# An adding transfer for GpSimd's two products, and half a tap moved from VectorE to GpSimd

### Which function is being tuned?

```python
w = softmax(weight_gen, axis=-1)                    # [B, S, 8 heads, 7 taps]
x_unf = x_pad[:, idx, :].reshape(B, S, K, H, group)  # 7 shifted copies of x, group = 24
out = np.einsum('bshk,bskhg->bshg', w, x_unf)
```

### What does the change do?

For every chunk but the last:

- GpSimd's addition of its two products becomes a transfer with addition (`dma_start(..., accum_op=ALU.add)`), which GpSimd issues after its subtraction for the next chunk's weights.
- VectorE makes only the second half of its last tap (tokens 4 to 7). GpSimd makes the first half (`part_product`) and adds to it the first half of VectorE's third product (`ADDED`).
- TensorE leaves those first 6 of the third product's 12 blocks out.
- GpSimd's weight tile holds three taps instead of two, and VectorE makes it before its last tap instead of after it; the sum of weights is placed ahead of the slot sum's gathering.

In the last chunk GpSimd makes half of the last tap and adds nothing. GpSimd's loop over chunks is unrolled.

```diff
+PT = 4
+XP = PT * D // P
+ADDED = 2
...
             def sums(c, par, last):
                 pool_product(c, par, KV, KV + par)
-                if not last:
-                    w_shift(c + 1, 1 - par)
                 pool_product(c, par, KV + 1, KV + 2)
                 if last:
+                    part_product(c, par)
                     return
+                w_shift(c + 1, 1 - par)
                 pool.wait_ge(pool_tap, c + 1)
                 pool.wait_ge(pool_last, c + 1)
-                nc.gpsimd.tensor_tensor(prod[:, KV + par, :], prod[:, KV + par, :], prod[:, KV + 2, :], ALU.add).then_inc(pool_add, 1)
...
+                nc.gpsimd.dma_start(prod[:, KV + par, :], prod[:, KV + 2, :], accum_op=ALU.add).then_inc(pool_add, 16)
+                part_product(c, par)
+                pool.wait_ge(part_tap, c + 1)
+                pool.wait_ge(tap, (KV - 1) * c + ADDED + 1)
+                part = prod[:, KV - 1, 0:PT * D]
+                nc.gpsimd.tensor_tensor(part, part, prod[:, ADDED, 0:PT * D], ALU.add).then_inc(part_add, 1)
...
+            def part_product(c, par):
+                t = K - KV
+                wait_for(pool, term, KV * c)
+                xs = heads(x_raw[:, par, t * D:(t + PT) * D])
+                ws = w_pool[:, par, 0:PT * H, t:t + 1].broadcast_to([P, PT * H, G])
+                nc.gpsimd.tensor_tensor(heads(prod[:, KV - 1, 0:PT * D]), xs, ws, ALU.mult).then_inc(part_tap, 1)
...
                 else:
                     pe.wait_ge(last_tap, c + 1)
-                add_term(c, k, k == 0, k == KV - 1 and final(c))
+                    if final(c):
+                        pe.wait_ge(part_tap, c + 1)
+                    else:
+                        pe.wait_ge(part_add, c + 1)
+                add_term(c, k, k == 0, k == KV - 1 and final(c), XP if k == ADDED and not final(c) else 0)
 
             def pool_term(c, par):
-                pe.wait_ge(pool_add, c + 1)
+                pe.wait_ge(pool_add, 16 * (c + 1))
                 add_term(c, KV + par, False, True)
...
                 wait_for(dve, term, KV * (c - 1) + k + 1)
+                if k == ADDED:
+                    wait_for(dve, part_add, c)
                 t = K - 1 - k
...
+                j = PT if k == KV - 1 else 0
+                xs = x_raw[:, par, (t + j) * D:t * D + JD].rearrange("p (a g) -> p a g", g=G)
...
+                if live(c + 1):
+                    w_sums(c + 1, 1 - par)
                 if live(c - 2) and not drain(c):
                     gather(c - 2, par)
                 if live(c + 1):
-                    w_sums(c + 1, 1 - par)
+                    w_recip(c + 1)
                 if live(c):
                     product(c, par, 3)
                 if live(c + 1):
-                    w_recip(c + 1)
+                    w_norms(c + 1, 1 - par, True)
                 if live(c):
                     product(c, par, 4)
                 if live(c + 1):
-                    w_norms(c + 1, 1 - par)
+                    w_norms(c + 1, 1 - par, False)
```

More of the change, by code:

```diff
@@ L151, in mixed_experts @@
         w_raw, o = at("w_raw", o, [P, 2, JW])
-        w_pool, o = at("w_pool", o, [P, 2, J * H, K - KV])
+        w_pool, o = at("w_pool", o, [P, 2, J * H, K - KV + 1])
         dT, o = at("dT", o, [P, 2, P])
@@ L219, in mixed_experts @@
         pool_tap, pool_last, pool_add = sem("pool_tap"), sem("pool_last"), sem("pool_add")
+        part_tap, part_add = sem("part_tap"), sem("part_add")
         term = sem("term")
@@ L329, in load @@
                 wait_for(sp, pool_last, c - 1)
+                wait_for(sp, part_tap, c - 1)
                 if isinstance(c, int) and c == 0:
@@ L453, in w_shift, with heads @@
                                         ALU.subtract).then_inc(w_sub, 1)
+            def heads(v):
+                return v.rearrange("p (a g) -> p a g", g=G)
             def pool_product(c, par, k, dst):
@@ L457, in pool_product @@
                     pool.wait_ge(x_in[par], 8 * (c - par) + 16)
-                    if isinstance(c, int) and c == 0:
+                    if c == 0:
                         pool.wait_ge(halo_in, 2 * nb * 16)
@@ L462, in pool_product @@
                 else:
-                    wait_for(pool, pool_add, c)
+                    wait_for(pool, pool_add, 16 * c)
                 t = K - 1 - k
-                xs = x_raw[:, par, t * D:t * D + JD].rearrange("p (a g) -> p a g", g=G)
+                xs = heads(x_raw[:, par, t * D:t * D + JD])
                 ws = w_pool[:, par, :, t:t + 1].broadcast_to([P, J * H, G])
-                nc.gpsimd.tensor_tensor(prod[:, dst, :].rearrange("p (a g) -> p a g", g=G), xs, ws, ALU.mult).then_inc(pool_tap if k == KV else pool_last, 1)
+                nc.gpsimd.tensor_tensor(heads(prod[:, dst, :]), xs, ws, ALU.mult).then_inc(pool_tap if k == KV else pool_last, 1)
@@ L485, in _ @@
-            sums(C - 2, 0, False)
-            sums(C - 1, 1, True)
+                nc.gpsimd.dma_start(prod[:, KV + par, :], prod[:, KV + 2, :], accum_op=ALU.add).then_inc(pool_add, 16)
[4 more added lines that the diff above has]
+                nc.gpsimd.tensor_tensor(part, part, prod[:, ADDED, 0:PT * D], ALU.add).then_inc(part_add, 1)
+            for c in range(C):
+                sums(c, c % 2, c == C - 1)
@@ L780, in _, with add_term @@
         def _(pe):
-            def add_term(c, src, first, last):
-                for n in range(XB):
+            def add_term(c, src, first, last, lo=0):
+                for n in range(lo, XB):
                     if first and n % 4 == 0:
@@ L1144, in w_recip, with w_norms @@
                 nc.vector.reciprocal(p_wr, p_wr).then_inc(w_rec, 1)
-            def w_norms(c, par):
+            def w_norms(c, par, pool_taps):
+                e = taps(w_exp[:, par, :], KS)
                 dve.wait_ge(w_rec, c + 1)
[L1148 to L1157, removed]
+                if pool_taps:
+                    wait_for(dve, part_tap, c - 1)
+                    nc.vector.tensor_tensor(w_pool[:, par], e[:, :, 0:K - KV + 1],
+                                            p_wr.unsqueeze(2).broadcast_to([P, J * H, K - KV + 1]), ALU.mult).then_inc(w_two, 1)
+                    return
                 wait_for(dve, last_tap, c)
@@ L1160, in w_norms @@
                                         ALU.mult).then_inc(w_norm, 1)
-                if start:
-                    first_taps()
             def product(c, par, k):
@@ L1170, in product @@
                 wait_for(dve, term, KV * (c - 1) + k + 1)
+                if k == ADDED:
+                    wait_for(dve, part_add, c)
                 t = K - 1 - k
-                xs = x_raw[:, par, t * D:t * D + JD].rearrange("p (a g) -> p a g", g=G)
-                ws = p_w5[:, :, t - (K - KV):t - (K - KV) + 1].broadcast_to([P, J * H, G])
-                nc.vector.tensor_tensor(prod[:, k, :].rearrange("p (a g) -> p a g", g=G), xs, ws, ALU.mult).then_inc(tap if k < KV - 1 else last_tap, 1)
+                j = PT if k == KV - 1 else 0
+                xs = x_raw[:, par, (t + j) * D:t * D + JD].rearrange("p (a g) -> p a g", g=G)
+                ws = p_w5[:, j * H:, t - (K - KV):t - (K - KV) + 1].broadcast_to([P, (J - j) * H, G])
+                nc.vector.tensor_tensor(prod[:, k, j * D:].rearrange("p (a g) -> p a g", g=G), xs, ws, ALU.mult).then_inc(tap if k < KV - 1 else last_tap, 1)
             def chunk_max(c):
@@ L1322, in _ @@
             w_recip(0)
-            w_norms(0, 0)
+            w_norms(0, 0, False)
+            w_norms(0, 0, True)
             chunk_loop(dve, step)
```

### Where does the old version spend its time?

The page is one execution under the profiler, slowest core; times in us unless marked ns, Lnnn a source line. Parts: engine busy times, 40 slices in busy tenths (PEclk is TensorE's granted clock), DMA queues, the critical chain, the costliest instruction groups (busy, mean ns, idle before and its releaser), DMA issues.

```text
span 524.1 us, 12531 instructions
## 1 busy us (share of the span) xinstructions
PE 509.3 (97%) x4064; PEld 472.5 (90%) x4064; DVE 407.0 (78%) x829; ACT 277.6 (53%) x612; POOL 222.2 (42%) x215
## 2 busy tenths in 40 slices
PE   6899999999999999999999999999999999999995
PEld 5799998899999658999999999999999999999995
DVE  6999999999998474877667777677776777767764
ACT  2244444444454353666556665556655566555662
POOL 5997888888874030522111521112511122111220
PEclk9999999999999999999999999999999999999999
DMA  8556667766320676140100341000330000100002
GB/s 266 182 186 184 199 223 227 222 207 203 123 106 2 215 227 183 37 136 39 53 30 30 89 117 55 30 30 31 110 121 30 30 31 32 60 30 30 31 30 68
DMA packets 36107, 55.49 MB, mean 106 GB/s; under 512 B 3180, under 2 KB 28972, under 8 KB 34408
## 3 DMA queue, kind: packets, MB, share of 16 engines
q1 hardware_dynamic: 35952, 54.76, 32.6%
q10 hardware_dynamic: 120, 0.28, 0.2%
HBM read 36.68 MB, written 11.01 MB: 91 GB/s over the span
## 4 chain that ended last, share of the span: by engine, by line
PE 89%; DVE 4%; ACT 2%; issue 1%; DMA 1%; POOL 0%; ACTq 0%; SPq 0%; DVEq 0%; POOLq 0%
PE bank L1036 33%; PE bank L785 20%; PE bank L1038 15%; PE bank L1008 11%; PE bank L816 3%; PE bank L827 3%; PE bank L853 2%; ACT xcT L597 1%; DMA w1e<-in_moe_w 1%; DVE prod L1174 1%; DVE logit L1252 1%; DVE rmx L1248 1%; PE bank L1050 1%; PE bank L841 1%; PE bank L843 1%
## 5 line engine op out<-in xcount | busy, mean ns | idle before, releaser
L1036 PE MATMUL bank<-w2s,h_hi 128*128 128x384 f32 x896 | 266.1, 353 | 0.0
L1038 PE MATMUL bank<-w2s,h_lo 128*128 128x192 f32 x896 | 224.2, 250 | 0.0
L1479 DVE SCALAR_TENSOR_TENSOR h_lo<-bank,h_hi 128x512 fp32r<-128x512 f32 x224 | 154.8, 691 | 73.5 <-ACT h_hi L738 60.7
L738 ACT ACTIVATE h_hi<-bank 128x512 fp32r<-128x512 f32 x224 | 135.0, 603 | 118.1 <-PE bank L1008 118.0
L1038 PEld LDWEIGHTS bank<-w2s,h_lo 128*128 128x128 f32 x896 | 170.4, 190 | 9.2
L1036 PEld LDWEIGHTS bank<-w2s,h_hi 128*128 128x128 f32 x896 | 168.9, 188 | 0.0
L528 POOL TENSOR_TENSOR y_all<-y_even 128x192 f32<-128x192 f32 x55 | 32.9, 598 | 228.4 <-ACT y_even L732 228.4
L785 PE MATMUL bank<-ident,prod 128*128 128x128 f32 x1020 | 119.5, 273 | 2.1 <-DVE prod L1174 2.1
L1174 DVE TENSOR_TENSOR prod<-x_raw,bank 128x1536 f32<-128x1536 f32 x70 | 119.8, 1744 | 0.1
L785 PEld LDWEIGHTS bank<-ident,prod 128*128 128x128 f32 x1020 | 111.9, 141 | 8.5 <-issue 4.5
L1008 PE MATMUL bank<-cT,gs 128*128 (+1 forms) x224 | 92.9, 415 | 0.1
(11 more groups left out here) (144 smaller groups left out, 382.1 us busy)
## 6 DMA issues: line engine op xcount, KB each, us to landing
x_raw<-in_x SPq DMA_DIRECT2D x13, 1344.0 KB, 6.1
out<-y_all SPq DMA_DIRECT2D x27, 384.0 KB, 2.4
sw<-in_moe_w SPq DMA_DIRECT2D x8, 768.0 KB, 8.7
cT<-eT_hi SPq DMA_DIRECT2D x32, 112.0 KB, 2.3
cT<-eT_lo SPq DMA_DIRECT2D x32, 112.0 KB, 2.3
w_raw<-in_weight_gen SPq DMA_DIRECT2D x14, 224.0 KB, 8.2
sw2b<-in_moe_w SPq DMA_DIRECT2D x1, 3072.0 KB, 15.9
sw2a<-in_moe_w SPq DMA_DIRECT2D x2, 768.0 KB, 8.3
```

What stands on the lines that cost most here:

```text
L738: nc.scalar.activation(h_hi[:, fc % 4, :], p_h[fc % 2][:, :], ACT.Relu).then_inc(hi_sb, 1)
L1036: nc.tensor.matmul(y_bank(par, s)[:, 0:2 * D], h_hi[:, fc % 4, s * P:(s + 1) * P], w2s[:, fc, :], start=(fc == 0), stop=False)
L1038: mm = nc.tensor.matmul(y_bank(par, s)[:, D:2 * D], h_lo[:, fc % 4, s * P:(s + 1) * P], w2s[:, fc, 0:D], start=False, stop=(fc == FC - 1))
L1479: nc.vector.scalar_tensor_tensor(h_lo[:, fc % 4, :], p_h[fc % 2][:, :], 0.0, h_hi[:, fc % 4, :].bitcast(F32), ALU.max, ALU.subtract).then_ ...
```

### How long did it take before?

| | |
|---|---|
| median of 3 runs | 525.01 us (524.88 to 526.4) |
| the profiled execution | 525.92 us |
| its span | 524.1 us |
| TensorE busy | 509.3 us (97%) |
| VectorE busy | 407.0 us (78%) |
| ScalarE busy | 277.6 us (53%) |
| GpSimd busy | 222.2 us (42%) |
| granted TensorE clock | 0.999 |

### What happened to the run time?

The kernel now needs 1.6% more time.

The kernel became slower: 533.51 us (median of 4 runs, 532.7 to 537.4) against 524.95 us before; the ratio is 1.0155, 95% interval 1.0118 to 1.0192. The profiled execution took 534.07 us with a span of 532.1 us.

The account below looks back on a forecast made before the run. TensorE and VectorE were taken to bound the chunk loop together, with GpSimd deciding whether the lap falls from 11.60 to about 10.9 us; at 11.1 us, 13 x 0.5 = 6.5 us takes 525.0 to 518.5 us, 8 in 10 between 514.5 and 528.

Parts of the forecast that it names:

- about that long would just fit: Adding transfer, 768 KB: landing in about the 6.1 us of a 1344 KB load would fit before GpSimd reuses the source buffer.
- forecast lap of 10.9: Chunk loop: TensorE and VectorE could both go round in about 10.9 us instead of 11.60, if GpSimd keeps up.
- 6 blocks less and half a tap less: Each chunk: TensorE loses 6 matmuls, worth 0.68 us; VectorE loses half a tap, 0.83 us, less 0.07 for wider weights.
- the forecast 0.68: Gain per chunk with GpSimd in time: 13 x 0.68 = 8.8 us, giving 516.2 us.
- The allowance for GpSimd: GpSimd busy 9.76 us a chunk, 1.16 us left of 10.9 for issue and waits; a lap of 11.1 us allowed.
- half product: GpSimd, each chunk: the added half product was priced at 1.42 us.
- half addition: GpSimd, each chunk: the added half addition was priced at 1.74 us, while the 3.47 us addition is dropped.
- a gain to each of 13 chunks: Whole chunk loop: 0.5 us gained in each of 13 chunks, 6.5 us in all.
- the transfer lands late among the loads: Chunk loop, one slower way: GpSimd's lap becomes 12.1 us and sets the loop, 13 x 0.5 us lost, 531.5 us.
- All slower outcomes together: Whole kernel: any result slower than before, chance 0.23, against 0.68 for faster and 0.09 for within 0.3%.

### Why was the prediction wrong?

**The main cause of the slower time.** The transfer that adds holds the 16 DMA engines for 3.87 us, twice the 1.93 us of a plain copy of the same 768 KB. Beside it, the loads of one lap (one chunk's turn through the loop: x, weights of the taps, expert weights) took 65.1% of the engines over 87.3 us for 17.25 MB in the kernel before, so 7.9 us for their 2.39 MB. Together that is 11.75 us of engine time in a lap (an estimate from these two shares), more than the 10.96 us to which the change brings the compute engines, and more than the 11.61 us that a lap took before. So over a row of laps with such a load in each, seven of them here, the change could not win. In fact the DMA engines were 99% busy there, the transfer landed in 8.9 us instead of 5.6, TensorE waited 1.53 us a lap for it, and a lap took 12.47 us, 0.7 us more than this sum; what that rest is was not followed up. It is shown from two sides: with the expert-weight loads cut to an eighth a lap took 10.99 us and the kernel 523.86 us; with the loads whole and the transfer copying instead of adding, 10.96 us and 523.25 us. Either makes the change faster than the kernel before (ratio 0.9948 in both).

**The step that failed: "about that long would just fit, since GpSimd reuses the source buffer some 6 us after the issue, and the loads leave pauses".** The landing time alone was right: 5.6 us where the engines have room. But the transfer was priced by its own landing, and its share of the engines was never added to the share in use. That share stood in the row of the loop before: 0.69 of 11.6 us, which leaves 3.6 us in the old lap and some 2.9 us in the forecast lap of 10.9, with 3.87 us to be put there. The room was in the profile, and the sum over the DMA engines was not made. The price was in no row: at the rate of the loads 768 KB would need about 2.6 us of the engines (an estimate from their 7.9 us for 2.39 MB), which would just have fitted. That the addition doubles a copy's engine time came out only with the runs.

**What was right.** That TensorE and VectorE bind together, and that 6 blocks less and half a tap less bring the lap to about 10.9 us: where the transfer lands in time the lap is 10.96 to 10.99 us, a gain of 0.62 to 0.65 us for the forecast 0.68. The allowance for GpSimd (a lap of 11.1 us) was slightly too cautious: its next instruction starts 0.6 us after the transfer is issued, and it keeps up with 10.96 us, although its half product takes 1.79 us for the forecast 1.42 and its half addition 1.83 for 1.74.

**A term left out: chunk 0.** The sum gave a gain to each of 13 chunks. In the first, TensorE's logits start 4.75 us later (26.25 instead of 21.50 us). GpSimd there has no earlier lap to hide its work in, and the subtraction that the next chunk's weights wait for ends 3.1 us later, at 15.79 us for 12.71. TensorE then stands still for 4.97 us and goes on at a lower clock. The subtraction is not the only limit: with it put back between GpSimd's products the logits still started at 26.81 us, since TensorE then waited until 21.67 us for GpSimd's half addition. The timelines of TensorE, before:

```profile
15.76 1.53 PE L785 MATMUL bank<-ident,prod 128*128 128x128 f32 x12 [0.85 <-DVE prod L1174]
17.88 2.84 PE L785 MATMUL bank<-ident,prod 128*128 128x128 f32 x24 [0.59 <-DVE prod L1174]
21.50 1.07 PE L827 MATMUL bank<-xcT,phi_sb 128*32 128x256 f32 x16 [0.78 <-ACT xcT L597]
```

and after:

```profile
19.43 6.04 PE L800 MATMUL bank<-ident,prod 128*128 128x128 f32 x36 [4.97 <-DVE prod L1190]
26.25 1.07 PE L846 MATMUL bank<-xcT,phi_sb 128*32 128x256 f32 x16 [0.78 <-ACT xcT L612]
```

This did not decide the result: with chunk 0 done as before the change, the logits started at 21.97 us and the kernel still took 534.36 us, because the laps beside the loads grew. It is why the change gives only about half a per cent where the transfer is cheap: with the copy in place of the addition chunk 0 lost 5.42 us and 12 laps gained 7.83 us, which leaves 2.41 us at the last chunk's logits (171.97 us for 174.38).

**What fell on the way.** Two explanations that the waits suggested did not hold. A second source buffer took away GpSimd's waits for the transfer, and the kernel took 527.6 to 537.6 us in four runs, with a lap of 12.18 us. Taking the subtraction out of the row between the second product and the next issue gave 530.6 to 538.9 us, with a lap of 12.85 us. GpSimd's wait was in the main a sign of the late landing, not its cause.

**The warning that came true.** The prediction named "the transfer lands late among the loads" as the strongest way to a slower kernel, at a lap of 12.1 us and 531.5 us; measured were 12.47 us and 533.51 us. The late landing came true; that the time is so near is in part luck. The prediction let GpSimd's lap set the loop and took 0.5 us from each of 13 chunks; in fact TensorE waited for the transfer too, seven laps lost 6.05 us, six gained 3.21 us, and chunk 0 lost 4.75 us. All slower outcomes together had a chance of 0.23. The row with the DMA share would have shown how little room there was, though without a price for the addition it would not have decided the matter.

What stays open: why some waits for the transfer grew so long that single laps took 15.1 us (with the second buffer) or 18.4 us (with chunk 0 as before) was not followed up; part of such a lap is a lower clock behind the wait, as the last section shows. Nor was it tested whether the adding transfer costs double because it reads two sources; only the cost was measured.

### What carries over to other kernels?

Work moved to a transfer is work on one more engine, and needs its own sum: the engines' share in use, times the lap in which it was measured, plus the transfer's engine time, against the lap that is aimed at. A landing time says nothing on that, and a shorter lap makes the loads' share grow by itself. Where no row prices a transfer of that kind, its engine time is the first thing to measure: here a copy in its place told the price of the addition. A wait that two engines end at the same moment points to what they both wait for, and freeing one of them moved little here.

### What did the runs show of the hardware that was not expected?

A transfer that adds took twice the engine time of a copy of the same size: 3.87 us against 1.93 us for 768 KB between places in SBUF, and 35.6% x 87.3 / 8 = 3.88 us with the small loads too, so it is not an effect of the traffic beside it. The Trainium skill's page "Collectives: The Full Stack" (Part 3, "The bandwidth ceiling: the fold count and why AG ≠ RS ≠ AR") says of another use of the adder, a reduction between cores, that the second source read, not the addition, halves its rate. The doubled cost here agrees with that in size; no run here separates the read from the addition.

Beside the whole loads the median copy landed in 5.7 us (engines at 0.88) and the median adding transfer in 8.9 us (1.00); beside the small loads the adding transfer landed in 5.6 us (0.80), about as soon as the copy among the whole ones. So one landing time does not tell the two prices apart, 3.87 and 1.93 us: it moves with the loads beside it.

A wait on TensorE cost more than its length. In chunk 0 the granted clock over 14.00 to 26.25 us was 0.72 of full speed, where before it was 1.00 over 12.0 to 21.5 us: after 4.97 us of standing still, 36 matmuls took 6.04 us, where the kernel before needed 4.09 us for as many in its later laps. The 0.72 is a mean between the two levels, 1.2 and 2.4 GHz, in that stretch. The same stands in the longest lap with chunk 0 done as before the change: after TensorE had waited 5.49 us for the transfer, the clock from 109.64 to 113.00 us was 0.50, the lower level, and 12 matmuls took 2.82 us, where 12 in the kernel after took 1.53 us.
